# The first head of a fused attention, MLP and expert kernel prepared without transfers, the next loads put first, and identity products on TensorE

## The diff under test

- SyncE: `proj` is no longer its transfer, and head 0's rounded copies and masks are no longer placed by transfers. After the first loads it waits for head 0's turning, loads head 2's queries and keys and head 0's values, waits for head 1's turning, loads head 3's, and only then places head 1.
- ScalarE: issues the two `proj` transfers first; copies the four 64 x 768 pieces of head 0's `qkT_hi` into place itself, between head 0's and head 1's copies of `qkT`; head 1's copies wait for GpSimd's remainders and the hash product of head 0.
- VectorE: makes `hash_w` last among its constants, makes `qkT_hi` of head 0 in place of GpSimd, and writes head 0's masks straight into `k_mask` and `q_mask` with four instructions over 12 partitions.
- GpSimd: no longer rounds head 0.
- TensorE: 9 identity products before head 0's turning, 2 behind it, 10 behind head 1's turning and the coefficients' product; the hash product of head 0 now comes ahead of head 1's turning.

```diff
--- before.py
+++ after.py
@@ -196,8 +196,8 @@
 
 
 
-        (ident_made, iota_made, zero_made, consts_in, hash_made, coef_ps, coef_made, abs_made) = map(sem, (
-            "ident_made", "iota_made", "zero_made", "consts_in", "hash_made", "coef_ps", "coef_made", "abs_made"))
+        (ident_made, iota_made, zero_made, consts_in, ab_in, hash_made, coef_ps, coef_made, abs_made) = map(sem, (
+            "ident_made", "iota_made", "zero_made", "consts_in", "ab_in", "hash_made", "coef_ps", "coef_made", "abs_made"))
         qk_in = [sem(f"qk_in{i}") for i in range(2)]
         win_in = [sem(f"win_in{i}") for i in range(2)]
         v_in = [sem(f"v_in{i}") for i in range(2)]
@@ -318,23 +318,18 @@
                                  inv_dram[par:par + 1, g:g + S - 1].to_broadcast([D, S - 1])).then_inc(scale_in, 16)
 
             load_qk(0, 0)
-            sp.dma_start(proj2[0:D, :], proj).then_inc(consts_in, 16)
-            sp.dma_start(proj2[D:P, :], proj).then_inc(consts_in, 16)
             load_qk(1, 1)
-            sp.dma_start(ab_row[:, 0:4], mlp_a.rearrange("(o n) -> o n", o=1)).then_inc(consts_in, 16)
-            sp.dma_start(ab_row[:, 4:6], mlp_b.rearrange("(o n) -> o n", o=1)).then_inc(consts_in, 16)
-            sp.wait_ge(qk_hi_made, 1)
-            place_hi(0)
-            sp.wait_ge(masked, 1)
-            place_masks(0)
+            sp.dma_start(ab_row[:, 0:4], mlp_a.rearrange("(o n) -> o n", o=1)).then_inc(ab_in, 16)
+            sp.dma_start(ab_row[:, 4:6], mlp_b.rearrange("(o n) -> o n", o=1)).then_inc(ab_in, 16)
+            sp.wait_ge(qk_turned, 2)
+            load_qk(2, 0)
             load_v(0, 0)
+            sp.wait_ge(qk_turned, 4)
+            load_qk(3, 1)
             sp.wait_ge(qk_hi_made, 2)
             place_hi(1)
             sp.wait_ge(masked, 2)
             place_masks(1)
-            for par in range(2):
-                sp.wait_ge(qk_turned, 2 * par + 2)
-                load_qk(2 + par, par)
             load_v(1, 1)
             load_win(0, 0)
             sp.dma_start(gates[:, :, 0:E], w_gate.rearrange("(c p) e -> p c e", p=P)).then_inc(gates_in, 16)
@@ -537,15 +532,18 @@
             pe.sem_inc(y_made, START)
 
             pe.wait_ge(ident_made, 2)
+            keep_clock(9)
             turn_qk(0, 0, 0)
             turn_qk(0, 0, 1, bank=ps_t[0])
+            keep_clock(2)
+            pe.wait_ge(hash_made, 6)
+            hash_qk(0, 0)
             turn_qk(0, 1, 0, bank=ps_t[1])
             turn_qk(0, 1, 1, bank=ps_s[0][:, 0, :])
-            pe.wait_ge(hash_made, 7)
-            hash_qk(0, 0)
-            pe.wait_ge(consts_in, 64)
+            pe.wait_ge(ab_in, 32)
             pe.wait_ge(zero_made, 3)
             pe.matmul(ps_o[:, 0:6], ones_row[:], ab_row[:, 0:6], start=True, stop=True).then_inc(coef_ps, 1)
+            keep_clock(10)
             pe.wait_ge(qk_copied, 4)
             scores(0, 0, first=True)
             scores(0, 1, first=True)
@@ -764,6 +762,8 @@
 
         @block.scalar
         def _(act):
+            for rows in (slice(0, D), slice(D, P)):
+                act.dma_start(proj2[rows, :], proj).then_inc(consts_in, 16)
             for signal in (logit_made, y_weighted, x_raw_made):
                 act.sem_inc(signal, START)
             nc.scalar.preload_act_table_set("natural_log_exp_and_others")
@@ -812,7 +812,13 @@
 
             copy_qk(0, 0, 0, first=True)
             copy_qk(0, 0, 1, bank=ps_t[0])
-            copy_qk(0, 1, 0, bank=ps_t[1])
+            act.wait_ge(qk_hi_made, 1)
+            for target, rows, part in ((k_mask, slice(0, D), slice(D, P)), (k_cross, slice(0, D), slice(D, P)),
+                                       (q_mask, slice(0, D), slice(0, D)), (q_cross, slice(D, P), slice(0, D))):
+                act.activation(target[0][rows, :], qkT_hi[part, :], ACT.Copy).then_inc(hi_in[0], 16)
+            act.wait_ge(qk_parts, 2)
+            act.wait_ge(hashed, 1)
+            copy_qk(0, 1, 0, first=True, bank=ps_t[1])
             copy_qk(0, 1, 1, bank=ps_s[0][:, 0, :])
             act.wait_ge(coef_ps, 1)
             act.activation(coef[:, 4:6], ps_o[:, 4:6], ACT.Abs).then_inc(coef_made, 1)
@@ -967,6 +973,23 @@
 
         @block.vector
         def _(dve):
+            def hi_of_first():
+
+                dve.wait_ge(qk_copied, 2)
+                dve.tensor_copy(qkT_hi[:], qkT[:]).then_inc(qk_hi_made, 1)
+
+            def mask_first():
+
+                dve.wait_ge(hashed, 1)
+                for hb in range(2):
+                    cols = slice(hb * HALF, (hb + 1) * HALF)
+                    for target, row in ((k_mask, HC * hb + ZK), (q_mask, HC * hb)):
+                        rows = slice(row, row + MR)
+                        dve.tensor_scalar(target[0][D:KR, cols], ps_p[rows, 0:HALF], hash_thr[rows, 2:3],
+                                          hash_thr[rows, 3:4], ALU.is_ge, ALU.mult).then_inc(mask_in[0], 16)
+                dve.wait_ge(mask_in[0], 64)
+                dve.sem_inc(masked, 1)
+
             def mask_rows(i, par, first=False):
 
                 dve.wait_ge(hashed, 2 * i + par + 1)
@@ -1026,12 +1049,7 @@
             dve.memset(coef[:, 6:7], 1.0 + 1e-6)
             dve.memset(hash_w[:], 0.0).then_inc(zero_made, 1)
             dve.memset(hash_thr[:], 0.0).then_inc(zero_made, 1)
-            dve.wait_ge(consts_in, 64)
             dve.wait_ge(zero_made, 3)
-            dve.tensor_copy(hash_w[0:D, 0:BITS], proj2[0:D, :]).then_inc(hash_made, 1)
-            dve.tensor_scalar(hash_w[0:D, BITS:MR], proj2[0:D, :], -1.0, None, ALU.mult).then_inc(hash_made, 1)
-            dve.tensor_scalar(hash_w[D:P, ZK:ZK + BITS], proj2[D:P, :], -1.0, None, ALU.mult).then_inc(hash_made, 1)
-            dve.tensor_copy(hash_w[D:P, ZK + BITS:ZK + MR], proj2[D:P, :]).then_inc(hash_made, 1)
             dve.wait_ge(iota_made, 1)
             dve.tensor_scalar(hash_thr[:, 0:1], iota_p[:], float(BITS), TINY, ALU.is_lt, ALU.mult).then_inc(abs_made, 1)
             dve.tensor_scalar(hash_thr[:, 1:2], iota_p[:], float(ZK + BITS), TINY,
@@ -1042,12 +1060,17 @@
             for hb in range(2):
                 dve.memset(hash_thr[HC * hb:HC * hb + ZK, 3:4], 1.0).then_inc(abs_made, 1)
                 dve.memset(hash_thr[HC * hb + ZK:HC * (hb + 1), 3:4], -BIG).then_inc(abs_made, 1)
-            dve.wait_ge(hash_made, 5)
+            dve.wait_ge(hash_made, 1)
             dve.tensor_copy(hash_thr[HC:P, 2:3], hash_thr[0:HC, 2:3]).then_inc(hash_made, 1)
+            dve.wait_ge(consts_in, 32)
+            dve.tensor_copy(hash_w[0:D, 0:BITS], proj2[0:D, :]).then_inc(hash_made, 1)
+            dve.tensor_scalar(hash_w[0:D, BITS:MR], proj2[0:D, :], -1.0, None, ALU.mult).then_inc(hash_made, 1)
+            dve.tensor_scalar(hash_w[D:P, ZK:ZK + BITS], proj2[D:P, :], -1.0, None, ALU.mult).then_inc(hash_made, 1)
+            dve.tensor_copy(hash_w[D:P, ZK + BITS:ZK + MR], proj2[D:P, :]).then_inc(hash_made, 1)
             dve.wait_ge(abs_made, 6)
             dve.wait_ge(hash_made, 6)
-            dve.sem_inc(hash_made, 1)
-            mask_rows(0, 0, first=True)
+            hi_of_first()
+            mask_first()
             dve.wait_ge(coef_made, 1)
             dve.tensor_scalar(coef[:, 0:4], ps_o[:, 0:4], -1.0, None, ALU.mult).then_inc(coef_made, 1)
             find_max(0, 0)
@@ -1386,10 +1409,11 @@
             pool.wait_ge(ident_made, 1)
             pool.affine_select(out=ident[:], in_=ident[:], pattern=[[-1, P]], compare_op=ALU.not_equal, fill=1.0,
                                base=0, channel_multiplier=1).then_inc(ident_made, 1)
-            for par in range(2):
-                hi_of_qk(0, par)
-                lo_of_q(0, par)
-                lo_of_k(0, par)
+            lo_of_q(0, 0)
+            lo_of_k(0, 0)
+            hi_of_qk(0, 1)
+            lo_of_q(0, 1)
+            lo_of_k(0, 1)
             routing_constants()
             for i in range(PAIRS):
                 for par in range(2):
```

## The computation

```python
q_bits = (np.einsum('bhsd,dk->bhsk', q, proj) > 0)      # 6 bits for each query, likewise for keys
mask = q_bucket[:, :, :, None] == k_bucket[:, :, None, :]
scores = np.where(mask, scale * np.matmul(q, k.transpose(0, 1, 3, 2)), -1e9)
attn = softmax(scores)
out = np.matmul(attn, v)                                 # 2 x 8 heads, 768 positions, head size 64
```

## Where the time went without the edit

| what | us |
|---|---|
| median of three runs (lowest to highest) | 866.7 (866.11 to 868.28) |
| the profiled execution's own time | 863.61 |
| its span, first to last instruction | 861.9 |
| TensorE busy | 796.3 (92%) |
| VectorE busy | 675.1 (78%) |
| ScalarE busy | 588.5 (68%) |
| GpSimd busy | 342.6 (40%) |
| stage A's attention, by the 16 evictions of a head's output (L793) | 52.3 to 297.9 |

### Its profile

One profiled execution on the slowest core, in us unless ns is written; L12 is line 12 of the kernel. 1 busy time (PEld: TensorE's weight loads), 2 busy tenths in 40 slices (PEclk: granted clock), 3 DMA queues, 4 the chain that ended last, 5 costly groups with the idle time before them and its releaser, 6 DMA issues.

```text
span 861.9 us, 16514 instructions
## 1 busy us (share of the span) xinstructions
PE 796.3 (92%) x5008; PEld 675.0 (78%) x5008; DVE 675.1 (78%) x1113; ACT 588.5 (68%) x1042; POOL 342.6 (40%) x304
## 2 busy tenths in 40 slices
PE   3699999999999849999999999998699999999996
PEld 2588787777777748899999999997578888888884
DVE  2477777767777369988779787785799999999982
ACT  1466666656656468877667767673299898889873
POOL 5153465345445212222222221220245676556452
PEclk9999999999999979999999999999899999999999
DMA  4555665566554233010000000006494111524940
GB/s 101 125 130 134 159 162 131 142 165 154 129 145 109 66 104 97 13 38 1 1 12 24 0 0 37 0 5 228 163 335 162 37 37 49 186 87 178 350 160 0
DMA packets 82308, 89.49 MB, mean 104 GB/s; under 512 B 34980, under 2 KB 58276, under 8 KB 82277
## 3 DMA queue, kind: packets, MB, share of 16 engines
q1 hardware_dynamic: 79236, 80.97, 32.4%
q0 software_dynamic: 3040, 8.13, 2.9%
HBM read 108.82 MB, written 8.18 MB: 136 GB/s over the span
## 4 chain that ended last, share of the span: by engine, by line
PE 62%; SPq 14%; DMA 8%; issue 6%; POOL 3%; ACT 2%; DVE 2%; POOLq 0%; ACTq 0%; DVEq 0%
PE ps_s L570 15%; PE ps_t L739 11%; PE ps_s L716 11%; PE ps_t L588 10%; DMA scale_row<-row_inverse_scratch 6%; SPq L299 5%; PE ps_o L588 5%; SPq L308 5%; SPq L293 3%; PE ps_s L725 2%; PE ps_t L498 1%; PE ps_o L512 1%; POOL qkT_hi L1308 1%; PE ps_s L483 1%; PE ps_o L703 1%
## 5 line engine op out<-in xcount | busy, mean ns | idle before, releaser
L1405 POOL TENSOR_TENSOR g_lo<-num_b,g_hi 128x384 fp32r<-128x384 f32 x64 | 66.1, 1033 | 219.4 <-ACT g_hi L854 139.9
L980 DVE TENSOR_REDUCE row_max<-ps_s 128x1 f32<-128x768 f32 x96 | 91.9, 957 | 61.9 <-PE ps_s L485 61.9
L1257 DVE TENSOR_TENSOR w_lo<-w_raw,w_hi 128x1024 fp32r<-128x1024 f32 x76 | 124.8, 1699 | 2.2 <-ACT w_hi L908 0.5
L781 ACT ACTIVATE probs<-ps_s,exp_bias,exp_scale 128x768 f32<-128x768 f32 x96 | 94.9, 989 | 16.7 <-DVE exp_bias L992 16.6
L570 PE MATMUL ps_s<-xT_hi,win_hi 128*128 (+1 forms) x256 | 88.0, 344 | 1.6 <-POOL win_lo L1349 1.6
L483 PE MATMUL ps_s<-k_mask,q_mask 76*128 76x384 f32 x192 | 76.8, 400 | 13.7 <-ACT probs L781 8.9
L787 ACT ACTIVATE probsT<-ps_t 128x384 f32<-128x384 f32 x96 | 46.9, 489 | 59.4 <-PE ps_t L498 59.2
L570 PE MATMUL ps_s<-xT_hi,win_lo 128*128 (+1 forms) x256 | 86.2, 337 | 0.0
L570 PE MATMUL ps_s<-xT_lo,win_hi 128*128 (+1 forms) x256 | 86.0, 336 | 0.0
L512 PE MATMUL ps_o<-probsT,v_raw 128*64 128x128 f32 x1152 | 84.1, 281 | 0.0
L498 PE MATMUL ps_t<-ident,probs 128*128 128x128 f32 x576 | 80.6, 277 | 0.6 <-DVE probsT L1008 0.6
(11 more groups left out here) (205 smaller groups left out, 2103.0 us busy)
## 6 DMA issues: line engine op xcount, KB each, us to landing
w_raw<-in_moe_w_dram SPq DMA_DIRECT2D x152, 512.0 KB
scale_row<-row_inverse_scratch SPq DMA_DIRECT2D x32, 191.8 KB, 3.5
win_raw<-in_moe_w_in_dram SPq DMA_DIRECT2D x16, 256.0 KB, 4.0
x_sb<-in_moe_w_out_dram SPq DMA_DIRECT2D x16, 256.0 KB, 2.7
qk_raw<-in_q_dram SPq DMA_DIRECT2D x16, 192.0 KB, 3.6
qk_raw<-in_k_dram SPq DMA_DIRECT2D x16, 192.0 KB, 3.9
k_mask<-qkT_hi SPq DMA_DIRECT2D x16, 192.0 KB, 2.8
q_mask<-qkT_hi SPq DMA_DIRECT2D x16, 192.0 KB, 3.2
```

Of the source, the lines that this page charges most:

```text
L781: act.activation(probs[c % 2][:].rearrange("p (b n) -> p b n", b=2), ps_s[c % 2][:, :, 0:HALF], ACT.Exp, bias=exp_bias[:, c:c + 1], scale= ...
L980: dve.tensor_reduce(row_max[:, c:c + 1], ps_s[c % 2][:, :, 0:HALF], AX.XY, ALU.max).then_inc(maxed, 1)
L1257: dve.tensor_tensor(w1_lo[par][:, c, :], w1_raw[:, c, :], w1_hi[par][:, c, :].bitcast(F32), ALU.subtract).then_inc(w1_lo_made, 1)
```

## On the chip

The edit saved 1.7% of the run time.

The changed kernel takes 851.64 us (median of 4 runs, 850.08 to 853.24) against 866.4 us before (866.05 to 868.28): a ratio of 0.9825, 95% interval 0.9801 to 0.985, so 14.8 us less. Forecast were 851.1 us and 15.6 us. The profiled execution took 850.9 us.

A forecast was written before the change was run, and what follows sets the result against it. Taken to bound the end: TensorE's opening waits, in the first 42 us. Scores 6 at 25.8 instead of 41.42 gave 15.6 us; median 866.7 - 15.6 = 851.1 us, 8 in 10 range 847.5 to 856.5.

The forecast's parts named there:

- first scores: TensorE's first scores of head 0: at 13.2 us against 19.48 before, 6.3 us earlier.
- scores 3: TensorE's scores of head 0, tile 3: at 18.8 us against 33.80 before, 15.0 us earlier.
- head 1's first: Scores 6, the first of head 1: at 25.8 us against 41.42 before, 15.6 us earlier.
- The two long waits of the earlier trace rows: Opening of the kernel before: 4.25 us until first scores at 19.48; 3.48 us for head 2's keys from 28.44.
- VectorE's rounding: Head 0's 128x768 rounding: taken as 0.83 us, GpSimd's time, ends 0.5 and 0.96; skill estimate 0.55.
- ScalarE's copies: Four 64x768 copies for head 0: 0.84 us each, 3.4 in all, hidden under GpSimd's subtractions.
- the masks: VectorE's four 12x384 mask instructions for head 0: 0.68 us each, 2.8 in all, 9.4 to 12.2.
- held by GpSimd's subtractions: Rival on head 0's masks: 1.80 us each beside GpSimd, first scores 3.4 later, gain 12.2, 854.5; chance 0.10.
- that rival: Clock does not rise early in the opening, so TensorE stays cold: gain 12, 854.7 us; chance 0.12.
- A beginning that is earlier by X moves both paces and the end by X: Middle of stage A: its loop starts from TensorE's work, so the opening's 15.6 us gain reaches the end whole.
- the rival that the middle gives part back: Transfers' loop sets the pace from the first heads, so only first scores' 6.3 us count: 860.4; chance 0.06.
- a sign of a wrong mechanism: Stage A evictions: mechanism wrong if the first came 15 us earlier and the last less than 12.

The follow-up runs named there:

- The second trace: The changed kernel, unchanged, executed once more for its trace: 848.91 us.
- the late loads: Changed kernel with the loads of heads 2 and 3 back behind head 1's placing: 858.89 us, ratio 0.9919.
- the part of the engines alone: Changed kernel with neither the early loads nor any identity product, head 0 still prepared by the engines: 859.64 us, ratio 0.9927.
- with the loop out of the way: Two of SyncE's four output placings moved behind the scale row's load: 839.47 us on the changed kernel, 855.69 us on the one before.
- the early loads alone: Kernel before with only the loads of heads 2 and 3 put ahead as in the change: 857.97 us, ratio 0.9895.

## Looking back

### Why the prediction was right, and where not

**Where TensorE's path goes.** Right within 0.35 us at every mark, mostly within 0.2: first scores 13.02 (13.2 forecast), scores 2 at 16.69 (16.7), scores 3 at 18.69 (18.8), 4 and 5 at 20.56 and 23.29 (20.9 and 23.5), head 1's first at 25.7 (25.8), first eviction at 36.54 (36.7). The second trace is 0.6 earlier throughout. The two long waits of the earlier trace rows were most of the gain: the late loads gave back 7.25 us of an expected 7, the products 2.6 of 2 to 3.5, and the part of the engines alone brought 6.8 of 7.

**Terms.** VectorE's rounding took 0.56, not the 0.83 that I took; the other price, the estimate of 0.55 by the Trainium skill (VectorE: DVE Perf Modes, perf-mode tier table), was right to 0.01. With it the first scores came the 0.2 earlier than forecast. ScalarE's copies (0.84 each) and the masks (0.67) were as priced. The mask instructions began at 8.71, not 9.4, since the hash product ran at full rate (0.87 for its four instructions, against 1.55 before). They were not held by GpSimd's subtractions, so this rival falls: 0.67 to 0.69 beside a subtraction of 1.81.

**The clock.** It was full at 7.1 us, so that rival falls too for the change as made. Without the products the first scores are cold, as in it, and the total was 854.27 against its 854.7; that the two agree is partly luck, since 2.0 us of its loss were cold products, which that kernel does not have. I gave the nine products ahead of the turning a part in the clock; without them it was full at 10.8 us, still before the first scores, and the median was the same.

**The middle.** The step that failed is "A beginning that is earlier by X moves both paces and the end by X". The scale row's loop did not keep its pace and its slack: in the first traces its rounds up to head 6 are 17.3 us against 16.8 before, and it holds TensorE two heads sooner (the fourth and fifth intervals are 17.25 and 17.15 us against 15.73 and 16.09 before). Between the fifth and the thirteenth eviction its rounds are 16.2 to 17.7 in the two traces after, and in other kernels there are heads near 19 where the clock fell. One measured part of the loss is the slow issue behind head 1, 0.7 to 1.6 us more between store and load than in the kernel before; why it is slow there stays open. The median gain came out at 14.8 us where 15.6 were forecast, and with the loop out of the way at 16.2; the intervals of these ratios, about 2 us either way, don't prove the difference. In single executions 12.7 to 17.5 us of gain can be had from the same two kernels (863.61 and 866.41 against 850.9 and 848.91). So the rival that the middle gives part back holds at most in the small: some 1 to 2 us and not 9.

The prediction named a sign of a wrong mechanism: a first eviction 15 us earlier and a last one less than 12. The first pair of traces shows just that, 15.76 and 11.65. The second pair doesn't, 16.37 and 16.66 (52.32 and 300.77 before, 35.95 and 284.11 after). So the sign tells more of the spread between single executions, 2.9 us at the last eviction, than of the mechanism. That the total came within 0.8 us of the forecast does not show that the middle was right: a round of the loop was never fixed, and its loss happened to be small.

**The profiled execution.** I took 15.6 off the median, not off the profiled 863.61, and that was the right base: the second trace of the kernel before, at 866.41, shows that the first one had a lucky middle, with quick issues and no fall of the clock in stage A.

### What to carry to other kernels

Rebuild the opening of a kernel instruction by instruction: durations of neighbouring rows gave each mark here within 0.35 us. A shift of the start is worth its full length only as far as the next stage is bound by the engine that was shifted; look for the first round in which another loop takes over, and what that loop's order costs: moving two issues behind a transfer that others wait for brought 12 us in the changed kernel and 11 in the one before, nearly as much as the whole change. Take two traces of the kernel before, since one execution can be some us off in a stage with waits.

### What the runs showed of the hardware

A wait of TensorE of 1.53 us was followed by 3.4 us at a granted clock of 0.50, and the head in which it fell took about 2 us longer than its neighbours. Waits as long mostly don't have that: in the first trace of the kernel before, the waits for an exponential between 60 and 300 us (waiting, releaser, total, times, longest) are nine, 8.9 us in all and up to 1.6 each, and the clock stayed full.

```profile
PE ps_s L483 <- ACT probs L781: 8.9, 9, 1.6
```

At the start, full clock came at 4.7 to 7.5 us in the six traces that begin with the nine products at 1.6, at 10.8 without the nine, and at 19.6 in the changed kernel without any; without products it came at 26.8 with the early loads alone, at 29.7 with the engines alone and at 36.2 in the kernel before.

An instruction of VectorE over 64 x 6 elements in SBUF took 1.80 us beside a subtraction of GpSimd, where with GpSimd idle the same took 0.16 to 0.17; one that reads PSUM was not held (0.67 for the masks, 0.96 for a maximum).

Half of SyncE's 480 to 490 issues of transfers in a trace take up to about 0.54 us, but in each of eight traces one to five take 1.2 to 1.8.
